# Down units between the last products of an up phase, up's first products between down's last units, later chunk rounding, and joined attention visits

### What does this kernel compute?

```python
def _attn_ref(q, k, v, mem_k, mem_v):
    B, H, S, D = q.shape                      # 4, 8, 768, 64
    chunk, left_ctx, right_ctx = (32, 16, 8)  # and 8 memory keys
    ...
    for c in range(S // chunk):
        ...
        scores = scale * np.matmul(q_c, k_full.transpose(0, 1, 3, 2))
        scores = scores - np.max(scores, axis=-1, keepdims=True)
        a = np.exp(scores)
        a = a / (np.sum(a, axis=-1, keepdims=True) + 1e-09)
        out[:, :, c_start:c_end] = np.matmul(a, v_full)
    return out

def _moe_ref(x, w_in, w_out):                 # x: 3072 x 512, d_ff = 2048
    h = x @ w_in
    relu6 = np.clip(h + 3.0, 0.0, 6.0)
    return (h * relu6 / 6.0) @ w_out

def _moe2_ref(x, w_in, w_out):
    h = x @ w_in
    return np.maximum(0.01 * h, h) @ w_out
```

### What was edited?

Four units of the down phase (product 2 of batch 0) are issued at the slots of `TAIL` inside up. On TensorE, up's first two products for m = 1 (`EARLY`) are issued before the third last and the second last unit of the down phase of m = 0, and the ScalarE snapshot of the first moves into down. The banks C and D change places in the down phase, with the waits that go with them. The S, A and V steps of attention share visits, 15 per batch where there were 26 slots. The roundings of an up phase's own chunks (2 to 7) move from 10, 9 and 8 slots before the chunk to 7, 4 and 1 before it on ScalarE, and from 9, 8 and 7 to 6, 3 and 0 on VectorE; the load of chunk c + 2 moves from 5 slots before chunk c to 2 after its start, and at the start of the second up phase the third chunk's load moves ahead of the second chunk's rounding.

```diff
--- before.py
+++ after.py
@@ -43,6 +43,9 @@
 BEND = {11: 4, 22: 10, 12: 12, 21: 13}
 GATE = {11: 5, 22: 11, 12: 13, 21: 14}
 LEFT_BLOCKS = (22, 11, 12, 21)
+TAIL = [7 * NJ - 1 + 2 * i for i in range(UNITS_PER)]
+EARLY = ((0, 1), (0, 2))
+HEAD = {-3: EARLY[0], -2: EARLY[1]}
 G_FIRST, G_EVERY = 178, 4
 
 
@@ -82,12 +85,12 @@
 
 
 GPS = 12
-STAGES = [("S", 0), ("S", 1)]
-for _i in range(GPS):
-    STAGES += [("A", _i), ("V", _i)]
-STAGE_SLOT = {st: 3 + (8 * n) // 5 for n, st in enumerate(STAGES)}
-for _i in range(2, GPS):
-    STAGE_SLOT["S", _i] = STAGE_SLOT["V", _i - 2]
+def visit(j):
+
+    return 3 + (20 * j) // 7
+
+
+STAGE_SLOT = {(kind, i): visit(i + ahead) for i in range(GPS) for kind, ahead in (("S", 0), ("A", 2), ("V", 3))}
 ALONE = 2 + 4
 
 
@@ -283,8 +286,8 @@
 
         def d_bank(b, op):
             if op == 4 and b == NB - 1:
-                return BANK_C
-            return {3: BANK_A, 1: BANK_B, 6: BANK_B, 5: BANK_B, 2: BANK_C, 7: BANK_D, 4: BANK_D}[op]
+                return BANK_D
+            return {3: BANK_A, 1: BANK_B, 6: BANK_B, 5: BANK_B, 2: BANK_D, 7: BANK_C, 4: BANK_C}[op]
 
         def d_block(banks):
             return ps[:, banks, 0:TH]
@@ -524,7 +527,7 @@
                     if J:
                         pe.wait_ge(summed[12], NJ * m + J)
                     elif m == 1:
-                        pe.wait_ge(d_summed[21], NB)
+                        pe.wait_ge(d_u3, 1)
                 elif op == 6:
                     pe.wait_ge(snapped1, NJ * m + J + 1)
                 elif op == 7:
@@ -545,22 +548,26 @@
 
             def up(m):
                 for s in range(U_SLOTS):
-                    if product(s):
+                    if product(s) and not (m == 1 and product(s) in EARLY):
                         u_product(m, *product(s))
+                    if s in TAIL:
+                        d_unit(m, TAIL.index(s))
                     if m == 0:
-                        for kind, n in stages_at(s, 0, "SA"):
-                            if kind == "A":
-                                turn(n)
-                            elif n % GPS < 2:
-                                scores(n)
+                        for _, n in stages_at(s, 0, "A"):
+                            turn(n)
                         for _, n in stages_at(s, 0, "V"):
                             mix(n)
-                            if n % GPS + 2 < GPS:
-                                scores(n + 2)
+                        for _, n in stages_at(s, 0, "S"):
+                            scores(n)
 
             def d_waits(m, b, op):
                 if op == 2:
-                    pe.wait_ge(*((d_summed[11], NB * m + b) if b else (summed[12], NJ * (m + 1))))
+                    if b:
+                        pe.wait_ge(d_summed[11], NB * m + b)
+                    elif m:
+                        pe.wait_ge(d_summed[21], NB)
+                    else:
+                        pe.wait_ge(x_done, GPS * NB)
                 elif op == 1:
                     if b:
                         pe.wait_ge(d_snapped[5], NB * m + b)
@@ -574,8 +581,8 @@
                 elif op == 7:
                     if b:
                         pe.wait_ge(d_summed[21], NB * m + b)
-                    elif m == 1:
-                        pe.wait_ge(d_summed[22], NB)
+                    else:
+                        pe.wait_ge(summed[12], NJ * (m + 1))
                 elif op == 5:
                     pe.wait_ge(d_snapped[6], NB * m + b + 1)
                 elif b < NB - 1:
@@ -613,7 +620,9 @@
                 mix(n)
             for m in range(2):
                 up(m)
-                for n in range(ND):
+                for n in range(len(TAIL), ND):
+                    if m == 0 and n - ND in HEAD:
+                        u_product(1, *HEAD[n - ND])
                     d_unit(m, n)
 
         @block.scalar
@@ -624,6 +633,8 @@
 
             def turned(n):
                 act.wait_ge(probs_turned, n + 1)
+                if n:
+                    act.wait_ge(mixed, n)
                 nc.scalar.copy(probs_T[:].rearrange("p a b -> p (a b)"), ps[0:KEYS, TURN_BANK, :]).then_inc(
                     probs_T_ready, 1)
 
@@ -728,7 +739,7 @@
                     if m == 0:
                         for _, n in stages_at(s, 1, "A"):
                             turned(n)
-                    if at(s, SNAP1) is not None:
+                    if at(s, SNAP1) is not None and (m == 0 or s > SNAP1):
                         snap1(m, at(s, SNAP1))
                     if at(s, SNAP5) is not None:
                         snap5(m, at(s, SNAP5))
@@ -753,23 +764,23 @@
                             exponentiate(n)
                     if m == 1 and s < 2:
                         high_2(2, s)
-                    if own_chunk(s, -10) is not None:
-                        high_01(2 * m, own_chunk(s, -10))
-                    if own_chunk(s, -9) is not None:
-                        high_S(2 * m, own_chunk(s, -9))
-                    if own_chunk(s, -8) is not None:
-                        high_2(2 * m, own_chunk(s, -8))
+                    if own_chunk(s, -7) is not None:
+                        high_01(2 * m, own_chunk(s, -7))
+                    if own_chunk(s, -4) is not None:
+                        high_S(2 * m, own_chunk(s, -4))
+                    if own_chunk(s, -1) is not None:
+                        high_2(2 * m, own_chunk(s, -1))
                     if next_chunk(s, 14) is not None:
                         high_2(2 * m + 1, next_chunk(s, 14))
                     if next_chunk(s, 6) is not None:
                         high_01(2 * m + 1, next_chunk(s, 6))
                     if next_chunk(s, 11) is not None:
                         high_S(2 * m + 1, next_chunk(s, 11))
-                    if m == 1 and s == 1:
+                    if m == 1 and s == 3:
                         high_S(2, 1)
-                    if m == 1 and s in (3, 4):
-                        load_raw(act, 2, s - 1)
-                    c = own_chunk(s, -5)
+                    if m == 1 and s in (1, 4):
+                        load_raw(act, 2, 2 + s // 4)
+                    c = own_chunk(s, 2)
                     if c is not None and c + 2 < CH:
                         load_raw(act, 2 * m, c + 2)
                     if s in (160, 161):
@@ -795,6 +806,8 @@
                     if n < ND:
                         high_d(m, n)
                     elif m == 0:
+                        if n - ND == RING - 1:
+                            snap1(1, 0)
                         high_u(1, 0, SEQ[n - ND])
                         if n - ND < 2:
                             high_01(2, n - ND)
@@ -969,14 +982,14 @@
                                 make_t(m, b, kind)
                     if m == 1 and s < 2:
                         low_2(2, s)
-                    if m == 1 and s == 2:
+                    if m == 1 and s == 4:
                         low_S(2, 1)
-                    if own_chunk(s, -9) is not None:
-                        low_01(2 * m, own_chunk(s, -9))
-                    if own_chunk(s, -8) is not None:
-                        low_S(2 * m, own_chunk(s, -8))
-                    if own_chunk(s, -7) is not None:
-                        low_2(2 * m, own_chunk(s, -7))
+                    if own_chunk(s, -6) is not None:
+                        low_01(2 * m, own_chunk(s, -6))
+                    if own_chunk(s, -3) is not None:
+                        low_S(2 * m, own_chunk(s, -3))
+                    if own_chunk(s, 0) is not None:
+                        low_2(2 * m, own_chunk(s, 0))
                     if next_chunk(s, 14) is not None:
                         low_2(2 * m + 1, next_chunk(s, 14))
                     if next_chunk(s, 7) is not None:
@@ -993,21 +1006,21 @@
                     if u == UNITS_PER - 1 and n > RING:
                         if op == 1:
                             dve.wait_ge(d_snapped[1], NB * m + b + 1)
-                            d_add(m, b, (d1, d1), BANK_C, d_summed[11])
+                            d_add(m, b, (d1, d1), BANK_D, d_summed[11])
                         elif op == 5:
                             dve.wait_ge(d_snapped[5], NB * m + b + 1)
                             dve.wait_ge(y_stored[11], 16 * (NB * m + b + 1))
                             d_add(m, b, (d1, d4), BANK_A, d_summed[12])
-                            d_add(m, b, (d4, d4), BANK_D, d_summed[22])
+                            d_add(m, b, (d4, d4), BANK_C, d_summed[22])
                         elif op == 7 and b == NB - 1:
                             dve.wait_ge(d_snapped[6], NB * m + b + 1)
                             dve.wait_ge(d_done, d_count(m, b, 7, u))
-                            d_add(m, b, (d2, d2), BANK_D, d_u3)
+                            d_add(m, b, (d2, d2), BANK_C, d_u3)
                         elif op == 4:
                             dve.wait_ge(d_done, d_count(m, b, 4, u))
```

(2 more changed lines are left out.)

### Where does the old version spend its time?

One profiled execution on the slowest core, in us unless ns is written; L12 is line 12 of the kernel. 1 busy time (PEld: TensorE's weight loads), 2 busy tenths in 40 slices (PEclk: granted clock), 3 DMA queues, 4 the chain that ended last, 5 costly groups with the idle time before them and its releaser, 6 DMA issues.

```text
span 1109.4 us, 18731 instructions
## 1 busy us (share of the span) xinstructions
PE 1066.8 (96%) x7104; PEld 1036.2 (93%) x7104; DVE 856.0 (77%) x1307; ACT 540.1 (49%) x898; POOL 114.5 (10%) x134
## 2 busy tenths in 40 slices
PE   6889999999999899999999899999999899999998
PEld 5669989989999899999999899999999899999998
DVE  5789987787788995867777798575698976859593
ACT  2447765565567744444444454243355444444441
POOL 1122200000014410000000241000125100000000
PEclk9999999999999999999999899999999899999999
DMA  8436635535347736252522362434368352524301
GB/s 215 126 94 196 190 117 159 186 116 156 121 142 249 235 129 201 71 195 90 185 87 86 116 207 98 171 115 171 131 204 273 136 185 86 193 92 162 124 29 43
DMA packets 90632, 163.19 MB, mean 147 GB/s; under 512 B 8528, under 2 KB 74064, under 8 KB 90032
## 3 DMA queue, kind: packets, MB, share of 16 engines
q1 hardware_dynamic: 86512, 147.32, 40.7%
q10 hardware_dynamic: 4032, 14.68, 4.1%
HBM read 99.06 MB, written 62.91 MB: 146 GB/s over the span
## 4 chain that ended last, share of the span: by engine, by line
PE 84%; DVE 8%; DMA 3%; issue 2%; ACT 2%; POOL 0%; SPq 0%; ACTq 0%; DVEq 0%; POOLq 0%
PE ps L602 42%; PE ps L541 34%; PE ps L478 3%; PE ps L501 3%; PE ps L490 2%; DMA w_raw<-in_w_down 2%; DVE o_lo L885 2%; DVE s L922 1%; DVE g L929 1%; DMA first_qk<-in_qk_t 1%; DVE o_lo L891 1%; DVE w_lo L855 1%; DVE w_lo L866 0%; DVE x L881 0%; ACT w_hi L654 0%
## 5 line engine op out<-in xcount | busy, mean ns | idle before, releaser
L541 PE MATMUL ps<-o_hi,w_hi 128*128 128x384 f32 x896 | 313.4, 350 | 17.6 <-DVE s L922 8.0
L541 PE MATMUL ps<-o_hi,w_lo 128*128 128x384 f32 x896 | 304.4, 340 | 0.0
L541 PE MATMUL ps<-o_lo,w_hi 128*128 128x384 f32 x896 | 303.9, 339 | 0.0
L602 PE MATMUL ps<-o_hi,w_hi 128*128 128x384 f32 x896 | 300.8, 336 | 0.0
L602 PE MATMUL ps<-o_lo,w_hi 128*128 128x384 f32 x896 | 300.8, 336 | 0.0
L602 PE MATMUL ps<-o_hi,w_lo 128*128 128x384 f32 x896 | 300.6, 335 | 0.0
L891 DVE TENSOR_TENSOR o_lo<-G,o_hi 128x768 fp32r<-128x768 f32 x224 | 213.7, 965 | 108.9 <-ACT o_hi L686 108.7
L686 ACT CAST o_hi<-G 128x768 fp32r<-128x768 f32 x224 | 187.5, 838 | 220.6 <-PE ps L602 197.8
L541 PEld LDWEIGHTS ps<-o_hi,w_hi 128*128 128x128 f32 x896 | 171.1, 191 | 26.6 <-issue 11.2
L541 PEld LDWEIGHTS ps<-o_lo,w_hi 128*128 128x128 f32 x896 | 171.7, 192 | 0.0
L541 PEld LDWEIGHTS ps<-o_hi,w_lo 128*128 128x128 f32 x896 | 171.3, 191 | 0.0
(11 more groups left out here) (61 smaller groups left out, 1035.0 us busy)
## 6 DMA issues: line engine op xcount, KB each, us to landing
g_dram<-g SPq DMA_DIRECT2D x256, 192.0 KB, 2.1
G<-g_dram SPq DMA_DIRECT2D x128, 384.0 KB, 4.4
qk<-in_qk_t SPq DMA_DIRECT2D x42, 330.0 KB
w_raw<-in_w_down ACTq DMA_DIRECT2D x16, 512.0 KB, 5.1
v_win<-in_v_w SPq DMA_DIRECT2D x42, 192.0 KB, 4.2
w_raw<-in_w_up ACTq DMA_DIRECT2D x12, 512.0 KB, 3.7
x<-d SPq DMA_DIRECT2D x16, 384.0 KB, 2.3
x<-x SPq DMA_DIRECT2D x4, 1536.0 KB, 7.2
```

What stands on the lines that cost most here:

```text
L541: last = nc.tensor.matmul(ps[:, u_bank(J, op), 0:TH], wt, ot, start=(n == 0 and op in (1, 2, 5)), stop=(n == 5), skip_group_check=True)
L602: last = nc.tensor.matmul(ps[:, banks.start + e, 0:TH], wt, ot, start=(fresh and c == 0 and i == 0), stop=(c == CH - 1 and i == 2), skip_g ...
```

### How fast was the old version?

| | before |
|---|---|
| median of 3 runs | 1107.72 us |
| the profiled execution, its own time | 1111.19 us |
| its span in the profile | 1109.4 us |
| TensorE (PE) busy | 1066.8 us, 96% |
| VectorE (DVE) busy | 856.0 us, 77% |
| ScalarE (ACT) busy | 540.1 us, 49% |
| GpSimd (POOL) busy | 114.5 us, 10% |
| mean DMA rate | 147 GB/s |

### Did it help?

New time over old: 0.9863, so faster.

The changed kernel takes 1092.86 us in the median of 4 runs (1092.14 to 1093.76), the kernel before 1108.72 us beside it; the ratio is 0.9863, 95% interval 0.9843 to 0.9884. The profiled execution's span falls from 1109.4 to 1092.0 us.

What follows compares the result with a forecast made beforehand. TensorE, busy for 96% of the span, was taken as the bound, so time could come only from idle gaps, slow clock and leaving the product stream. 12.5 + 1 + 2 + 5 = 20.5 us gave about 1088 us, range 1080 to 1098.

Steps and rivals of the forecast that it cites:

- I estimate 0.15 us for each merged visit.: Attention: visits go from 26 to 15 per batch, 11 x 3 x 0.15 = 5 us gained, less in the first batch.
- 12.5 us, and about 1 us: Ends of both up phases: waits and slow clocks vanish, 12.5 us; a shorter wait ahead of the first gives about 1 us.
- the moved units' own operands as ready: Four down units moved between up's last products: operands already rounded, so waits of 3.25 and 4.03 us and slow clocks go.
- net gain about 2 us: Middle, end of down into second up: snapshot wait of 4.60 us nearly gone, new wait of about 3 us; net about 2 us.
- The wait of up's early first product for the block sum: Middle, three units before the end of down: TensorE would wait about 3 us for block sums, again with a slow clock.
- shrinks to nearly nothing: Middle: TensorE's 4.60 us wait for a snapshot behind a chunk's rounding nearly vanishes because the load goes out earlier.
- late roundings that hold ScalarE on loads: At 12 chunks, late snapshots make TensorE wait about 2 us, slow clocks behind: 1122 us; slower by over 0.5%: chance 0.03.

### Why was the prediction right, and where its steps failed?

Forecast were 1088 us with a range of 1080 to 1098 us, faster with a chance of 0.93; measured were 1092.86 us. The direction and the range held, the sum of 20.5 us was 4.6 us above the measured 15.9 us, and one of its terms, attention's, came out right in sign for a wrong reason.

**The cause of the gain.** Two parts carry it, about equally. First, more room at the start of each attention batch: TensorE's waits for VectorE there fell from 2.37 us to 0.48 us in batch 2 and to none in batch 3. With the visits alone put back to their old slots the kernel took 1101.98 us; with the visits still separate, but the second scores one slot later and every visit behind them two, it took 1091.05 us. Second, down units between the last products of up: with these units alone put back behind up it took 1101.55 us. A third part worked against them: with the two products of the second up phase that are issued early put back behind down it took 1085.82 us. The swap of the banks C and D and the later rounding in the second up phase were not run by themselves.

**"I estimate 0.15 us for each merged visit."** This step failed. The forecast priced the entries into and exits from the product stream at 5 us in all. The price of a visit's steps turned out the same either way: 1.91 us for a transpose visit plus a mix-and-scores visit, 1.91 us for the three together. What the 10.5 us in attention's stretches came from was read past in the old trace: in each of batches 2 and 3 TensorE waited 0.60 us for the scores' bank and 1.77 us for normalised probabilities, 2.37 us together, which the forecast quoted as all the idle time of a batch and left out of the sum. The new visit formula also moves the second scores from slot 4 to 5 and the first transpose from slot 6 to 8, and most of the waits go with that: the batches are 1.70 and 2.49 us shorter. In batch 1, where VectorE is busier (80.16 of the 90 us from 60 to 150 us, against 67.00 of 85 us in batch 2), the same move is worth more: 93.19 us with the old slots against 88.58 us with separate visits spaced out. It took 95.07 us before; the other 1.9 us are little more than the 1.5 us by which kernels with the same code in this batch differ, and no run shows what they come from.

**The ends of up, "12.5 us, and about 1 us".** The mechanism was right: the waits of 3.25 and 4.03 us and the half clock behind them are gone, and so is the shorter wait of 1.24 us ahead of the first. The term was too large: the stretches at both ends got 3.89 and 5.63 us shorter, 9.5 us, not 13.5 us. All of the old excess at the two ends, 15.2 us, was there to be won, but 5.7 us were given back a few units later. The old wait had given VectorE time to get ahead; now TensorE reaches product 3 of down while VectorE needs 3.5 us for each unit that TensorE does in 2.1 us, and it stalls four times, between 0.77 and 1.17 us. With these sums cut short the stalls went, and one run took 1086.71 us; with the units back behind up, and so with the old waits, there were no such stalls either. The forecast took the moved units' own operands as ready, and did not ask for those of the units behind them.

**The middle, "net gain about 2 us".** The sign was wrong: the stretch from the end of the first down phase into the second up phase is 1.9 us longer. The wait of up's early first product for the block sum, forecast at about 3 us with a slow clock, measured 2.96 us with 11 matmuls at the slow pitch; that step held. The failed step was that the old wait of 4.60 us "shrinks to nearly nothing": a wait of 2.90 us for ScalarE's snapshot was left, with 11 slow matmuls more. The two products issued early are missing here: behind the last down unit TensorE has three products to do before it needs that snapshot, where it had five, and the snapshot comes hardly sooner. In the trace it stands behind the load that was moved forward, which waits, on ScalarE's own queue, for a VectorE rounding that comes only behind the last down unit. With the two early products back behind down the kernel took 1085.82 us and that wait was 1.52 us, now behind a sum of GpSimd: the early products cost 7.0 us. They hid a saving of 5.9 us in this stretch. The forecast put such a saving down to the earlier load; the trace points at least in part to the order on ScalarE, where the snapshot no longer stands behind the rounding that waits for that load. No run separates the two.

**The rival, late roundings that hold ScalarE on loads (1122 us).** It did not occur: the 1160 matmuls of the second up phase took 201.74 us against 201.49 us. With the roundings of the first up phase put back the kernel took 1093.13 us, no difference from 1092.86 us.

Together, by the stretches: 10.5 + 9.5 - 1.9 = 18.1 us gained, less 0.7 us of small differences, is the 17.4 us between the profiled spans; the medians differ by 15.9 us.

### What carries over to other kernels?

When a change regroups small steps, compare first what it does to the distance between a producer and its consumer; a shift of one or two slots was worth 9 to 11 us here (1101.98 us against 1092.86 us with visits joined and 1091.05 us with them separate), while the grouping itself was worth nothing. When waiting time is filled with later work, follow the engines that used the wait to get ahead: the filled gap comes back at the first stage where they are slower than the one they feed. And before issuing a product early, find when its bank comes free and what else the engines queue behind it: here two products issued early saved no wait and cost 7 us.

### What did the runs show of the hardware?

The pitch of a 384-column matmul has two values here, 0.1733 us at a granted clock of 1.00 and 0.32 us at 0.50. The Trainium skill ("TensorE: Matmul & The Clock Gate", "Wait — 56ns, not 53.3ns?") states columns over 1.2 GHz at the slow clock and columns over 2.4 GHz plus 2.5 ns at the fast one. The first rule gives 320 ns, and the trace agrees; the second gives an estimate of 162.5 ns, and the trace has 173.3 ns, which decides.

The slow pitch need not begin when work resumes after a wait, and the length of the wait alone does not say whether it comes. After the waits of 3.25 and 4.03 us of the kernel before it was there when work resumed, for 18 matmuls each. In the changed kernel it began 0.5 us after a wait of 2.96 us had ended, and 1.5 us after one of 2.90 us (from 624.58 us, with work resumed at 623.12 us), for 11 matmuls each. In the kernel with short operand sums the same wait of 2.96 us, which ended at 602.90 us, was followed by none:

```profile
598.00:604.00 6.00, 3.04 (x18) 2.75 (x17) 4.97 (x7) 3.21 (x4) 0.00 (x0) 1.00 0.07 28
604.00:608.00 4.00, 4.00 (x25) 4.00 (x24) 1.32 (x2) 0.84 (x1) 0.00 (x0) 1.00 0.39 154
```

After waits of 1.24 us (kernel before) and 1.52 us (early products put back) it did not come either. But at the start of an attention batch, among its small matmuls, a wait of 1.53 us (visits at their old slots) and one of 1.86 us (separate visits with more room) were followed by a granted clock of 0.50, 1.6 and 1.9 us after work had resumed. So a wait can have a second cost, by an estimate from these counts 1.6 us (11 matmuls at 0.32 in place of 0.1733 us) or 2.6 us (18 matmuls), or none, and it can lie in a stretch without any idle time.
